# Attention and two dense layers: the hash products moved behind all products with v, and one wait on GpSimd

**Profiler page.** The page is one execution under the profiler, slowest core; times in us unless marked ns, Lnnn a source line. Parts: engine busy times, 40 slices in busy tenths (PEclk is TensorE's granted clock), DMA queues, the critical chain, the costliest instruction groups (busy, mean ns, idle before and its releaser), DMA issues.

```text
span 623.9 us, 10322 instructions
## 1 busy us (share of the span) xinstructions
PE 614.5 (98%) x3361; PEld 536.2 (86%) x3361; DVE 448.1 (72%) x845; ACT 395.8 (63%) x734; POOL 206.7 (33%) x189
## 2 busy tenths in 40 slices
PE   8999999999999999999999999999999999999998
PEld 6999999999999987888888888888888888888886
DVE  6889898989888968976565555676666676756562
ACT  8988888989888866664454444565555355545452
POOL 8458779798777520000000000000000032323330
PEclk9999999999999999999999999999999999999999
DMA  7577878767776322320000000021110023232421
GB/s 205 153 186 186 200 181 207 175 156 185 199 191 159 82 74 79 102 85 18 0 1 0 1 1 1 17 51 50 52 52 17 1 67 101 55 99 52 81 71 51
DMA packets 48548, 56.83 MB, mean 91 GB/s; under 512 B 29896, under 2 KB 33152, under 8 KB 48512
## 3 DMA queue, kind: packets, MB, share of 16 engines
q1 hardware_dynamic: 48224, 56.32, 35.4%
q10 hardware_dynamic: 288, 0.06, 0.1%
HBM read 25.29 MB, written 3.19 MB: 46 GB/s over the span
## 4 chain that ended last, share of the span: by engine, by line
PE 84%; POOL 4%; DMA 3%; issue 3%; SPq 3%; DVE 2%; ACT 1%; DVEq 0%; POOLq 0%; ACTq 0%
PE out L1467 11%; PE h L393 10%; PE acc L1274 7%; PE acc L1276 7%; PE acc L1275 7%; PE h L374 7%; PE h L376 7%; PE h L375 7%; PE probs_t L1017 7%; PE pv_out L1043 6%; PE scores L985 6%; DMA moved<-pv_sb 3%; SPq L482 2%; POOL qk_lo L607 1%; DVE held L865 1%
## 5 line engine op out<-in xcount | busy, mean ns | idle before, releaser
L871 DVE TENSOR_TENSOR pt_lo<-probs_t,pt_hi 128x512 fp32r<-128x512 f32 x144 | 94.2, 681 | 26.6 <-ACT pt_hi L733 26.6
L1319 POOL TENSOR_TENSOR st<-st 128x1 f32<-128x1 f32 x12 | 10.0, 833 | 283.4 <-DVE st L1414 283.4
L1151 ACT ACTIVATE u_sb<-h 128x512 f32<-128x512 f32 x48 | 28.7, 598 | 112.6 <-PE h L376 112.6
L733 ACT ACTIVATE pt_hi<-probs_t 128x512 fp32r<-128x512 f32 x144 | 80.3, 595 | 27.2 <-PE probs_t L1017 27.2
L865 DVE TENSOR_SCALAR_CACHE_REDUCE held<-scores 128x768 f32<-128x768 f32 x96 | 90.6, 945 | 1.6 <-PE scores L985 1.6
L714 ACT ACTIVATE probs<-held,nmax 128x768 f32<-128x768 f32 x96 | 89.9, 937 | 1.4 <-DVE held L865 1.0
L1043 PE MATMUL pv_out<-pt_hi,v_hl 128*128 128x256 f32 x288 | 75.4, 297 | 0.1
L1017 PE MATMUL probs_t<-id_sb,probs 128*128 128x128 f32 x576 | 71.4, 273 | 4.0 <-POOL qk_lo L607 3.5
L1017 PEld LDWEIGHTS probs_t<-id_sb,probs 128*128 128x128 f32 x576 | 64.8, 140 | 8.8 <-issue 6.9
L1043 PE MATMUL pv_out<-pt_lo,v_hl 128*128 128x256 f32 x288 | 71.4, 282 | 0.0
L1229 DVE TENSOR_SCALAR u_sb<-u_sb 128x512 f32<-128x512 f32 x48 | 20.5, 427 | 66.6 <-ACT u_sb L1151 66.6
(11 more groups left out here) (145 smaller groups left out, 1499.9 us busy)
## 6 DMA issues: line engine op xcount, KB each, us to landing
w_raw<-in_w SPq DMA_DIRECT2D x16, 512.0 KB, 4.5
qk_raw<-in_qk_t SPq DMA_DIRECT2D x15, 384.0 KB, 4.7
q_hh<-qk_hi SPq DMA_DIRECT2D x30, 192.0 KB, 4.5
w_raw<-in_w SPq DMA_DIRECT2D x16, 256.0 KB, 2.6
v_raw<-in_v SPq DMA_DIRECT2D x16, 192.0 KB, 3.8
moved<-pv_sb SPq DMA_DIRECT2D x16, 192.0 KB, 4.3
inv_all<-inv_rows SPq DMA_DIRECT2D x16, 192.0 KB, 4.5
out<-osb SPq DMA_DIRECT2D x12, 256.0 KB, 2.0
```

Of the source, the lines that this page charges most:

```text
L733: nc.scalar.activation(blocks(pt_hi, jj, g), bankful(g), ACT.Copy).then_inc(s_ph[g], 1)
L871: nc.vector.tensor_tensor(blocks(pt_lo, jj, g), bankful(g), blocks(pt_hi, jj, g), ALU.subtract).then_inc(s_pl[g], 1)
```

**Starting point.**

| | before |
|---|---|
| measured, median of 3 runs | 626.68 us (625.34 to 626.88) |
| profiled execution: own time / span | 626.08 us / 623.9 us |
| PE busy | 614.5 us, 98% of the span |
| DVE busy | 448.1 us, 72% |
| ACT busy | 395.8 us, 63% |
| POOL busy | 206.7 us, 33% |
| transposes of probabilities (L1017), first and last start | 11.0 and 226.4 us |
| hash products in the loop (L954, L955) | 28 + 28, median 339 and 338 ns |
| products with v (L1043) | 288 + 288, mean 297 and 282 ns |
| VectorE's first two mark writes (L893), 12x384 each | 0.47 us from 6.78, 0.95 us from 7.28 |
| GpSimd's first scaling (L602) | 1.01 us from 7.01 |
| granted TensorE clock, whole span | 0.999 |

**Reference program.**

```python
def _attn_ref(q, k, v, proj):           # q, k, v: (2, 8, 768, 64), proj: (64, 6)
    q_bits = (einsum('bhsd,dk->bhsk', q, proj) > 0)
    k_bits = (einsum('bhsd,dk->bhsk', k, proj) > 0)
    q_bucket = sum(q_bits * 2**arange(6)); k_bucket = sum(k_bits * 2**arange(6))
    mask = q_bucket[:, :, :, None] == k_bucket[:, :, None, :]
    scores = where(mask, q @ k^T / 8, -1e9)
    return softmax(scores) @ v
x = attention out, heads side by side   # (1536, 512)
h = x @ w_in                            # (1536, 2048)
x = (h * tanh(softplus(h))) @ w_out     # (1536, 512)
h = x @ w_in2                           # (1536, 1024)
s = h * softmax(h)
out = layernorm(s) * g @ w_out2         # (1536, 512)
```

**Patch.** In the first part, GpSimd waits for VectorE's first two mark writes (`s_mk0`) before it begins the split of head 1. In TensorE's loop, the products with v are cut into thirds instead of halves; in each step all twelve are issued one after the other, and in the middle step the four hash products come behind them. The waits for the hash's inputs (`s_lo`, and `c_both` in the first head) move with the hash, from ahead of the transposes to behind the products with v. In the middle step of the first head the hash stood behind all products with v already.

```diff
--- before.py
+++ after.py
@@ -672,6 +672,8 @@
                 nc.gpsimd.tensor_copy(q_lm[0:DH, 0, 0:HALF], qk_lo[0:DH, 0, 0:HALF]).then_inc(s_first, 1)
                 pool.wait_ge(s_first, 2)
                 pool.wait_ge(s_first_a, 3)
+
+                pool.wait_ge(s_mk0, 2)
                 split_qk(1, 1, 0)
                 split_v(0, 0, 0)
 
@@ -1020,14 +1022,14 @@
                         elif (odd, kt) == (0, 5):
                             last.then_inc(s_te, 1)
 
-                def pv(t, jj, half):
+                def pv(t, jj, third):
 
                     if jj < 0:
                         t, jj = t - 1, jj + 2 * QT
                     g, i, s, gg = pair_of(t, jj), 2 * t + jj // QT, jj // QT, (jj // 2) % 2
                     if not exists(g, NQ // 2):
                         return
-                    if half == 0:
+                    if third == 0:
                         upto(s_pe, pe, g)
                         if isinstance(g, int) and g == 0:
 
@@ -1035,7 +1037,7 @@
                         for k in range(3):
                             pe.wait_ge(s_pl[k], g + 1)
                         pe.wait_ge(s_vl, i + 1)
-                    for kt in range(3 * half, 3 * half + 3):
+                    for kt in range(2 * third, 2 * third + 2):
                         w = v_hl[:, s, kt].rearrange("p a d -> p (a d)")
                         for part_ in (pt_hi, pt_lo):
                             first = kt == 0 and part_ is pt_hi
@@ -1043,7 +1045,7 @@
                             last = nc.tensor.matmul(po[:, :], w,
                                                     part_[:, gg, kt].rearrange("p c q -> p (c q)"),
                                                     start=first, stop=fin)
-                    if half == 1:
+                    if third == 2:
                         last.then_inc(s_pv, 1)
 
                 def keep_warm(count):
@@ -1084,24 +1086,22 @@
 
                                 pe.wait_ge(s_max, NQ)
                                 up(pe, 0)
-                            if p == 1 and exists(i + 2, NHEAD):
+                            transposes(t, jj, i + 3 if p == 2 else 0)
+                            pv(t, jj - 2, 0)
+                            pv(t, jj - 2, 1)
+                            pv(t, jj - 2, 2)
+                            if p == 1:
 
                                 if first_head:
                                     pe.wait_ge(c_both, 3)
-                                pe.wait_ge(s_lo, i + 3)
-                            transposes(t, jj, i + 3 if p == 2 else 0)
-                            pv(t, jj - 2, 0)
-                            if first_head and p == 1:
-                                pv(t, jj - 2, 1)
-                            if p == 1:
+                                if exists(i + 2, NHEAD):
+                                    pe.wait_ge(s_lo, i + 3)
                                 for half in range(2):
                                     bit_sums(i + 2, h, half, pair_of(t, jj))
-                            if not (first_head and p == 1):
-                                pv(t, jj - 2, 1)
                 attention_loop(pe, body)
                 up(pe, 1)
-                for half in range(2):
-                    pv(NPAIR - 1, 2 * QT - 2, half)
+                for third in range(3):
+                    pv(NPAIR - 1, 2 * QT - 2, third)
                 up(pe, 2)
```

**Predicted.** TensorE was taken to set the pace in the attention, up to about 230 us. From 626.7 us, less 3.5 for the waits and 0.4 at the start, plus 0.7 for the later hash: 623.5 us, range 621.8 to 626.3.

**Effect.** Run time went down by 1.1%.

The changed kernel took 619.33 us (619.15 to 619.52) against 626.32 us for the kernel before on the same chip: ratio 0.989, 95% interval 0.9873 to 0.9907. It is 7.0 us faster, where 3.2 us was forecast. The profiled executions show the same: spans of 623.9 us before and 617.1 us after.

A forecast was written before the change was run, and what follows sets the result against it.

The forecast's parts named there:

- That the wait would vanish: TensorE's attention loop: behind transposes and all twelve products with v, over 2 us later, the low halves are already there.
- What the wait was worth: TensorE's six waits for GpSimd's low halves ahead of transposes, up to 0.7 us each: 3.5 us gained.
- The price of the later hash: Attention steps with a hash: it ends later, 0.05 us of stall allowed in each of 14 steps, 0.7 us lost.
- The start: Kernel start: GpSimd's first scaling waits for VectorE's two mark writes, so lower scores wait less; up to 0.4 us gained.
- The rival: Late hash delays exponential and row maximum; TensorE loses 0.45 us in each of 14 steps: 629.1 us; chance of slower 0.10.

**Why the forecast had the direction and missed the size.**

The kernel became 7.0 us faster, 626.32 to 619.33 us. **The cause is the place of one wait.** TensorE used to wait for GpSimd's low halves of query and key ahead of its transposes, though only the four hash products behind them read those halves. With that wait alone moved to directly ahead of the hash products the kernel took 620.18 us against 626.29, 6.1 us less; the whole change gave 7.0 us here and 6.2 when it was timed again (619.71 against 625.91). With the products' order alone changed it took 625.71, and with GpSimd's new wait alone 627.07. The 0.1 to 0.9 us between the wait alone and the whole change are within the scatter of the runs, and their cause stays open.

**That the wait would vanish: right.** The transposes, products with v and hash lie in this order, and the low halves are ready only up to 1.1 us after the transposes start in most middle steps of the changed kernel (1.9 us in head 0), while the hash starts 2.75 us after them. No wait for them is left.

**What the wait was worth: the step that failed.** The forecast took 3.5 us from the list of waits, six of up to 0.7 us. With the wait alone moved it was worth 6.1 us: 4.9 in the steps ahead of a hash, 0.6 in the hash steps themselves, and 0.6 at the first middle step. Each is more than the list told:
- The list counts idle time from the drawn end of the matmul before. A score is drawn 0.34 us long and the next instruction normally starts 0.17 us after it, so each listed wait is 0.17 us too short: in one step it was 1.02 us from the start of the last score to that of the transposes, less 0.17 is 0.85, where the list says 0.68. The distances between the starts give it all: the steps ahead of a hash step lasted 4.14 to 5.02 us where undisturbed ones take 4.14, and the surplus adds to 4.9 us (0.88, 0.42, 0.74, 0.82, 0.84, 0.88, and 0.21, 0.12, 0.01). The first six, less 0.17 each, are the 3.5 us of the list; the last three are hardly in it.
- The ten hash steps whose transposes started 0.12 to 0.14 us behind the end of the low halves lasted 4.97 to 5.00 us; the two whose low halves had been there for over 1 us lasted 4.92 and 4.93. (The thirteenth, of head 1, lasted 4.98 without a wait ahead of its transposes, and its cause stays open.) With the wait alone moved, the 13 hash steps of the stretch together took 0.64 us less.
- The first middle step, in head 0, waited for the low halves too: its transposes started 0.10 us behind them, 0.79 us after the last score, which is 0.62 us lost. The list has this wait as 0.5 us of "issue" and not under GpSimd's low halves, and the forecast left it out. With the wait alone moved this step began 0.58 us earlier (15.61 against 16.19). The step itself then took 0.18 us longer and the one behind it 0.19 less, so the lead stayed.

The same error shows in the busy time. Over 42 steps of the attention, TensorE's busy time fell from 186.12 to 183.32 us by the whole change, with the same 1397 matmuls, so 2.8 us of the "busy" time was waiting too. The Trainium skill's page "Perfetto Trace Analysis", section "Identifying the Most-Contended Engine", says that the busy share of matmuls is no good measure of how near TensorE is to its limit, since they are pipelined, and points to the share of weight loading instead. The trace agrees: with TensorE busy 98% of those steps (186.12 of 189.67) there were 6.35 us to gain; the weight loads' share rose from 181.69 of 189.67, 95.8%, to 180.51 of 183.32, 98.5%.

**The price of the later hash, 0.7 us: too high, and with a gain left out.** The forecast allowed 0.05 us of stall in each of 14 steps, since the hash ends later. It does end 0.72 us later, ScalarE waits 6.7 us for it in 13 steps, and VectorE's bits end 0.05 us before the transposes in every second head, 0.12 in the others, where it was 0.3 before and 0.1 was forecast. In the step behind, the transposes then lose 0.05 us in half of the heads (4.19 against 4.14). But a hash step also got shorter, 4.84 us where it was 4.92 without a wait. Ahead of the change the first hash product could not start before VectorE had written the lower part of the first bank: its weight load started at 168.36, 0.05 us behind the end of that part (167.62 + 0.69), and the second hash product followed 0.28 us behind the first, where it is 0.18 now. Behind all twelve products nothing of this is left. In the traces the 42 steps took 184.14 us with the wait alone moved and 183.32 in the changed kernel, which would be a gain of 0.8 us by the order; but the changed kernel's second trace has 183.70, and those without GpSimd's wait 183.56 and 184.02, so the gain is anything from 0.1 to 0.8 us. The times beside each other on one chip, 620.18 with the old order and 620.25 with the new, neither with GpSimd's wait, don't show it, so the order is worth under 1 us and its sign isn't shown by timing.

**The start, 0.4 us: not carried.** The forecast let GpSimd wait until VectorE had written its marks, so that these are written faster, and said that nobody waits for GpSimd's work, which slips by 0.8 us. The mark is indeed written in 0.47 us instead of 0.95 and the lower scores start 0.47 us earlier. On the contention of VectorE and GpSimd, the Trainium skill's "GPSIMD Engine Reference", section "Specifications", says that GpSimd shares its SBUF interfaces with VectorE and contends with some of VectorE's instructions; the trace agrees, 0.95 us for the mark beside GpSimd's scaling and 0.47 without it. But the changed kernel with and without GpSimd's wait took 619.71 and 619.76 us. That nobody waits for GpSimd did not hold: head 1's transfers wait for its halves. They went out from 10.15 us instead of 8.98, the marks of head 1 stood behind them in the queue, and head 1's scores started at 19.62 us instead of 19.02, though the hash ahead of them had started 0.19 us earlier. That ate the lead. In the kernel before, the same GpSimd wait alone cost 0.8 us (627.07 against 626.29), since there the first middle step's transposes still waited for GpSimd's late low halves, 17.40 against 16.19 us.

**The rival, a late hash that stalls TensorE by 0.45 us a step and gives 629.1 us, did not come.** ScalarE's extra wait fitted in its idle time: its waits for the transposes fell from 27.2 to 13.9 us as those for the hash rose from nearly none to 6.7. The rival's kind of stall shows in small in one trace of the changed kernel without GpSimd's wait: over the 42 steps, weight loads of scores waited five times for VectorE's row maximum, 0.9 us in all. There it was not the hash: each of the five came 2.7 us behind the start of a mark write of VectorE that took 1.07 to 1.14 us beside GpSimd's work, in place of 0.47.

**What to carry to other kernels.**

A wait belongs directly ahead of the first instruction that needs it, not at the top of its step: on an in-order engine that is the bottleneck, everything between is held up too. Size such a wait by the distance of the starts around it against the same pair in an undisturbed step, and compare whole steps, since a list of idle times counts from the drawn ends of pipelined matmuls and was short by 0.17 us each here, and one of the seven waits stood in it under "issue". And before work is moved to spare an engine a step, see whether the engine waits for another one a step later: the new order alone gave its gain straight back to a longer wait (3.5 to 5.1 us), and the earlier start was lost at a transfer that had waited for the engine held back.

**What the runs showed of the hardware.**

A restart behind a wait cost TensorE a little more than the wait: a step whose transposes began with one took 0.07 us longer from start to start than the same step without (4.99 against 4.92 us), and about 0.04 us longer where the hash stood behind all products with v (4.88 or 4.89 against 4.84); its twelve transposes took 1.28 us to the first product with v instead of 1.23.

VectorE began to write the first bits, ahead of all that the edits touch, at 6.18 to 6.82 us in different executions, and this start scatter is larger than what the start part of the change could give.

VectorE's mark write of 56x384 took 0.47 us with GpSimd idle, and 1.10 to 1.14 us in the four cases of one trace in which 0.9 us of GpSimd's scaling of 128x768 fell within it: it was stretched by 0.63 to 0.67 us.
